# Attention of a fused attention and two-layer kernel rebuilt, with a third of a later matrix product moved in beside it

**Trace summary.** The page is one execution under the profiler, slowest core; times in us unless marked ns, Lnnn a source line. Parts: engine busy times, 40 slices in busy tenths (PEclk is TensorE's granted clock), DMA queues, the critical chain, the costliest instruction groups (busy, mean ns, idle before and its releaser), DMA issues.

```text
span 1115.9 us, 18776 instructions
## 1 busy us (share of the span) xinstructions
PE 1099.6 (99%) x6560; PEld 1029.4 (92%) x6560; DVE 541.4 (49%) x1312; ACT 428.3 (38%) x1087; POOL 215.9 (19%) x361
## 2 busy tenths in 40 slices
PE   6999999999999999999999999999999999999998
PEld 5888888889999999999999999999999999999997
DVE  7888888896852212122122256553433334343333
ACT  5999999983212212112122121232323223232222
POOL 6677777784001001001010000000000000000000
PEclk9999999999999999999999999999999999999999
DMA  6455555566432002020020034300101010010000
GB/s 157 123 142 135 130 138 136 140 178 188 127 95 85 1 10 76 1 87 1 1 85 1 1 113 132 115 19 1 57 1 57 1 41 16 0 56 0 29 1 29
DMA packets 107741, 75.46 MB, mean 68 GB/s; under 512 B 60768, under 2 KB 93536, under 8 KB 107680
## 3 DMA queue, kind: packets, MB, share of 16 engines
q1 hardware_dynamic: 107680, 74.62, 23.6%
HBM read 55.65 MB, written 18.95 MB: 67 GB/s over the span
## 4 chain that ended last, share of the span: by engine, by line
PE 97%; DVE 1%; SPq 1%; issue 1%; ACT 0%; DMA 0%; POOL 0%; DVEq 0%
PE ps L1133 20%; PE ps L1135 19%; PE ps L1134 19%; PE ps L1205 18%; PE ps L1060 6%; PE ps L1044 5%; PE ps L998 3%; PE ps L1019 2%; PE ps L1020 2%; PE ps L1001 1%; PE ps L1021 1%; PE ps L1027 1%; PE ps L1028 1%; SPq L326 0%; PE ps L1029 0%
## 5 line engine op out<-in xcount | busy, mean ns | idle before, releaser
L1205 PE MATMUL ps<-weights,hid 128*128 128x512 f32 x864 | 213.5, 391 | 0.7 <-DVE hid L767 0.7
L1205 PEld LDWEIGHTS ps<-weights,hid 128*128 128x128 f32 x864 | 160.7, 188 | 28.9 <-DVE hid L767 1.1
L1133 PE MATMUL ps<-acts_odd,weights 128*128 128x384 f32 x480 | 161.6, 337 | 0.8 <-issue 0.8
L1134 PE MATMUL ps<-acts_odd,weights 128*128 128x384 f32 x480 | 161.5, 336 | 0.0
L1133 PE MATMUL ps<-acts,weights 128*128 128x384 f32 x480 | 161.0, 335 | 0.4 <-DVE acts L767 0.4
L1135 PE MATMUL ps<-acts_odd,weights 128*128 128x384 f32 x480 | 161.4, 336 | 0.0
L1135 PE MATMUL ps<-acts,weights 128*128 128x384 f32 x480 | 161.0, 335 | 0.0
L1134 PE MATMUL ps<-acts,weights 128*128 128x384 f32 x480 | 160.7, 335 | 0.0
L916 DVE TENSOR_TENSOR probs<-ps,probs 128x384 f32<-128x384 f32 x72 | 40.1, 557 | 245.4 <-PE ps L1135 245.4
L767 DVE TENSOR_TENSOR hid<-probs,hid 128x384 fp32r<-128x384 f32 x168 | 94.1, 560 | 97.5 <-ACT hid L727 55.7
L933 DVE TENSOR_SCALAR probs<-probs 128x384 f32<-128x384 f32 x96 | 34.5, 360 | 179.6 <-ACT probs L725 179.6
(11 more groups left out here) (88 smaller groups left out, 1864.7 us busy)
## 6 DMA issues: line engine op xcount, KB each, us to landing
late<-cum_scratch SPq DMA_DIRECT2D x32, 288.0 KB, 3.4
x_scratch<-late SPq DMA_DIRECT2D x64, 144.0 KB, 2.4
stage<-in_moe_w_out_dram SPq DMA_DIRECT2D x28, 256.0 KB, 3.4
xraw<-x_scratch SPq DMA_DIRECT2D x6, 768.0 KB, 5.4
y_scratch<-probs SPq DMA_DIRECT2D x6, 768.0 KB, 4.2
xraw<-y_scratch SPq DMA_DIRECT2D x6, 768.0 KB, 5.5
raw<-in_q_dram SPq DMA_DIRECT2D x32, 128.0 KB, 2.4
raw<-in_k_dram SPq DMA_DIRECT2D x32, 128.0 KB, 2.5
```

The costliest lines, as they stand in the source:

```text
L1133: nc.tensor.matmul(o, w(0), x(0), start=start, stop=False)
L1134: nc.tensor.matmul(o, w(0), x(1), start=False, stop=False)
L1205: last = nc.tensor.matmul(o, hid[:, r, a, m * P:(m + 1) * P], weights[:, at:at + DM], start=u == 0 and a + w_lo == 0, stop=u == U2 - 1 and ...
```

**Starting point.**

- median of 3 runs: 1118.34 us (1117.37 to 1118.82)
- profiled execution, span: 1115.9 us
- TensorE matmul busy: 1099.6 us, 99%
- VectorE busy: 541.4 us, 49%
- ScalarE busy: 428.3 us, 38%
- GpSimd busy: 215.9 us, 19%
- chain that ended last: TensorE 97%
- granted TensorE clock, slices of the span: 9 tenths or more in all 40

**Reference program.**

```python
q, k, v: (4, 8, 576, 64); f: (4, 8, 576)                    # float32
scores = q @ k.T / 8 + cum[..., :, None] - cum[..., None, :]   # cum = cumsum(log f)
scores = where(above the diagonal, -1e9, scores)
x = (softmax(scores) @ v) -> (2304, 512)
x = (sigmoid(x @ w_gate) * (x @ w_val)) @ w_out              # 512 -> 1536 -> 512
h = x @ w_in                                                 # 512 -> 2048
out = where(h > 0, h, exp(h) - 1) @ w2_out                   # 2048 -> 512
```

**Change tried.** The 64-row tile of each head comes first, and the tiles are worked from the widest to the narrowest. q and k of a head lie side by side and are turned together in five transposes of float32; they are cut into high and low behind the turn, and a DMA copies k's high part to the other 64 partitions. The mask is added by GpSimd to the diagonal block of the decay row, and the matmuls that added it are gone. Probabilities are turned in blocks of 128 throughout. The value product (x @ w_val) of the first three token tiles is computed during attention: four products of three matmuls make one unit, and one such group stands in each of six places of a step, in steps 10 to 33. Its result goes to DRAM and is read back in the gated layer. Token tiles are now 512 wide, four and one of 256. The loops are written out. The diff below is cut; functions of the old kernel that go away are left out.

```diff
+    T = 512
     QT = 5
-    FULL = S // P
...
-    NT = TOK // T
-    TS = T // P
...
+    assert (B, H, S, D) == (4, 8, 576, 64) and (NK, U1, U2) == (4, 12, 16)
+    START = [0, 64, 192, 320, 448, 576]
+    ROWS = [64, 128, 128, 128, 128]
+    WIDTH = [64, 192, 320, 448, 576]
...
+    TILES = [(i * T, min(T, TOK - i * T)) for i in range((TOK + T - 1) // T)]
+    EARLY_TILES = 3
+    ORDER1 = [2, 0, 1, 4, 3]
+    ORDER2 = [2, 0, 1, 3, 4]
+    VISITS = [0, 1, 2] + ORDER1[1:]
+    FIRST1 = 2
+    FIRST2 = len(VISITS)
+    STEPS = NH + 2
+    GROUPS = 6
+    VAL_STEP = 10
+    N1 = U1 * len(ORDER1)
+    N_EARLY = U1 * EARLY_TILES
+    STORED = [ORDER1.index(t) for t in ORDER2]
...
+        def early_unit(g):
+            n, kk = divmod(g, NK)
+            return n, n // U1, n % U1, kk
+        def group_at(s, i):
+            g = GROUPS * (s - VAL_STEP) + i
+            return g if VAL_STEP <= s and 0 <= g < NK * N_EARLY else None
...
+            def double_k(h):
+                sp.wait_ge(s_qhi, 2 * h + 2)
+                sp.dma_start(k2[0:D, h % 2, 0, :].bitcast(F32), k2[D:2 * D, h % 2, 0, :].bitcast(F32)).then_inc(s_kdup[h % 2], 16)
...
+            def store_early(n):
+                tile, j = divmod(n, U1)
+                sp.wait_ge(s_ve, n + 1)
+                sp.dma_start(h_d[j, :, tile * T:(tile + 1) * T], gval[:, n % 2, :]).then_inc(s_vst[n % 2], 16)
+            def load_early(n):
+                t0, w = TILES[ORDER1[n // U1]]
+                need(sp, s_g, n - 1)
+                sp.dma_start(vbuf[:, n % 2, 0:w], h_d[n % U1, :, t0:t0 + w]).then_inc(s_vld[n % 2], 16)
...
+            def hide(h, t):
+                if t == QT - 1:
+                    pool.wait_ge(s_decay[h % 2], 16 * (h // 2) + 16)
                 else:
+                    pool.wait_ge(s_max, QT * h + nth(t + 1) + 1)
+                d = decay[0:ROWS[t], h % 2, START[t]:START[t + 1]]
+                nc.gpsimd.tensor_tensor(d, d, mask[0:ROWS[t], 0:ROWS[t]], ALU.add).then_inc(s_mask, 1)
...
+            def cut_v(h):
+                pool.wait_ge(s_rawv[h % 3], 32 * (h // 3) + 32)
+                need(pool, s_pv, h - 2)
+                nc.gpsimd.tensor_scalar(v2[:, h % 3, :, 0:D], rawv[:, h % 3], 1.0, 1.0, ALU.mult, ALU.mult
+                                        ).then_inc(s_vhi, 1)
+            def cut_v_lo(h):
                 pool.wait_ge(s_vhi, h + 1)
...
+            def qk_hi(h, a):
+                if a == 0:
+                    act.wait_ge(s_qt, h + 1)
+                    need(act, s_score, QT * (h - 1))
+                lanes = slice(a * D, (a + 1) * D)
+                dst = q2[lanes, h % 2, :] if a == 0 else k2[lanes, h % 2, 0, :]
+                nc.scalar.copy(dst, flat[lanes, Q_AT:Q_AT + S]).then_inc(s_qhi, 1)
...
+            def take_early(n):
+                act.wait_ge(s_early, n + 1)
+                need(act, s_vst[n % 2], 16 * (n // 2))
+                nc.scalar.copy(gval[:, n % 2, :], ps[:, n % 2, :]).then_inc(s_ve, 1)
...
+            def qk_lo(h, a):
+                dve.wait_ge(s_qhi, 2 * h + a + 1)
+                lanes = slice(a * D, (a + 1) * D)
+                if a == 0:
+                    cut_lo(q2[D:2 * D, h % 2, :], flat[lanes, Q_AT:Q_AT + S], q2[lanes, h % 2, :]
+                           ).then_inc(s_qlo, 1)
+                else:
+                    cut_lo(k2[0:D, h % 2, 1, :], flat[lanes, Q_AT:Q_AT + S], k2[lanes, h % 2, 0, :]
+                           ).then_inc(s_qlo, 1)
...
+            def qk_turn(h):
+                pe.wait_ge(s_raw[h % 3], 64 * (h // 3) + 64)
+                need(pe, s_qlo, 2 * h)
+                need(pe, s_o, h - 2)
+                for c in range(QT):
+                    both = raw[:, h % 3, c, :, :].rearrange("p a d -> p (a d)")
+                    last = nc.tensor.transpose(flat[:, Q_AT + c * P:Q_AT + (c + 1) * P], both, ident[:, :])
+                last.then_inc(s_qt, 1)
+            def scores(h, t):
+                if t == 4:
+                    pe.wait_ge(s_qlo, 2 * h + 2)
+                    pe.wait_ge(s_kdup[h % 2], 16 * (h // 2) + 16)
+                    need(pe, s_max, QT * h)
+                elif t in (3, 2):
+                    pe.wait_ge(s_max, QT * h + 1)
                 else:
+                    pe.wait_ge(s_max, QT * h + (3, 2)[t])
+                r = h % 2
+                q0 = START[t]
+                qs = q2[:, r, q0:q0 + P]
+                a, b = s_cols(t)
+                edges = [a, b] if t < 4 else [a, S_AT + 512, b]
+                for lo, hi in zip(edges, edges[1:]):
+                    o = flat[:, lo:hi]
+                    nc.tensor.matmul(o, qs, k2[:, r, 0, lo - a:hi - a], start=True, stop=False)
+                    last = nc.tensor.matmul(o, qs, k2[:, r, 1, lo - a:hi - a], start=False, stop=True)
+                last.then_inc(s_score, 1)
+            def turn(h, t):
+                need(pe, s_ptlo, {1: TURNS * h, 2: 0, 3: TURNS * h + 1, 4: TURNS * h + 3}[t])
+                if t == 1:
+                    pe.wait_ge(s_prob, QT * h + 1)
+                    nc.tensor.transpose(flat[:, t_at(1):t_at(1) + P], probs[:, h % 2, 0:P], ident[:, :])
+                pe.wait_ge(s_prob, QT * h + t + 1)
+                for kt in range(t + 1):
+                    c0 = PCOL[t] + (0 if kt == 0 else START[kt])
+                    o = t_at(t) + (64 + 192 * kt if t == 1 else kt * P)
+                    last = nc.tensor.transpose(flat[:, o:o + P], probs[:, h % 2, c0:c0 + P], ident[:, :])
+                last.then_inc(s_pt, 1)
+            def products(h):
+                pe.wait_ge(s_vlo, h + 1)
+                if h + 2 < NH:
+                    pe.wait_ge(s_qlo, 2 * h + 6)
                 else:
+                    pe.wait_ge(s_o, h)
+                pe.wait_ge(s_ptlo, TURNS * h + TURNS)
+                vs = v2[:, h % 3]
+                o = flat[:, Q_AT + 448:Q_AT + 512]
+                for a in range(2):
+                    nc.tensor.matmul(o, vs[:, 0, :], turned_probs(a, 0, 0, 64), start=a == 0, stop=a == 1)
+                for kt in range(QT):
+                    q0 = max(START[kt], 64)
+                    o = flat[:, Q_AT + 512 + q0 - 64:Q_AT + 512 + S - 64]
                     for a in range(2):
...
+            def up(o, block_, visit, kk):
+                w = tile_of(visit)[1]
+                return three(o, lambda lo: block_[:, lo, kk * P:(kk + 1) * P],
+                             lambda lo: halves_of(visit)[lo][:, kk, 0:w], kk == 0, kk == NK - 1)
+            def early(s, i):
+                g = group_at(s, i)
+                if g is None:
+                    return
+                n, tile, j, kk = early_unit(g)
+                if kk == 0:
+                    need(pe, s_ve, n - 1)
+                    if tile == 0:
+                        pe.wait_ge(s_wlo, j + 1)
+                if j == 0:
+                    pe.wait_ge(s_xlo, NK * tile + kk + 1)
+                last = up(ps[:, n % 2, :], wv[:, j], tile, kk)
+                if kk == NK - 1:
+                    last.then_inc(s_early, 1)
+            qk_turn(0)
+            for s in range(STEPS):
+                turned, scored, more = 1 <= s <= NH, s < NH, s + 1 < NH
+                if scored:
+                    scores(s, 4)
+                early(s, 0)
+                if s >= 2:
+                    products(s - 2)
+                early(s, 1)
+                if turned:
+                    turn(s - 1, 1)
+                if scored:
+                    scores(s, 3)
+                early(s, 2)
+                if more:
+                    qk_turn(s + 1)
+                if turned:
+                    turn(s - 1, 2)
+                early(s, 3)
+                if scored:
+                    scores(s, 2)
+                if turned:
+                    turn(s - 1, 3)
+                early(s, 4)
+                if scored:
+                    scores(s, 1)
+                    scores(s, 0)
+                early(s, 5)
+                if turned:
+                    turn(s - 1, 4)
+            def gate(ti, j):
+                n = U1 * ti + j
+                visit = FIRST1 + ti
+                if ti == 0:
+                    pe.wait_ge(s_wlo, C_GO + 2 * j + 1)
+                if j == 0:
+                    pe.wait_ge(s_xlo, NK * visit + NK)
+                if n >= 2:
+                    pe.wait_ge(s_g, n - 1)
+                else:
+                    pe.wait_ge(s_ve, N_EARLY - 1 + n)
                 for kk in range(NK):
+                    last = up(ps[:, n % 2, 0:tile_of(visit)[1]], gate_w(j), visit, kk)
+                last.then_inc(s_gate, 1)
+                if n >= N_EARLY:
+                    for kk in range(NK):
+                        last = up(ps[:, 2 + n % 2, 0:tile_of(visit)[1]], wv[:, j], visit, kk)
+                    last.then_inc(s_val, 1)
+            def down(ti, j):
+                n = U1 * ti + j
+                w = TILES[ORDER1[ti]][1]
+                if ti == 0:
```

(223 more changed lines are left out.)

1245 lines of the change are left out of this document (439 added, 806 removed).

**After the run.** New time over old: 1.143, so slower.

The changed kernel takes 1278.14 us (median, 1273.56 to 1280.93) where the kernel before took 1118.09 us, a ratio of 1.143 with a 95% interval of 1.140 to 1.145: 160 us slower. The profiled execution has a span of 1276.9 us.

The account below looks back on a forecast made before the run. TensorE was taken to bound both attention and layers. Layers lose 104 us, attention gains 57, so 47 us less, with 4 held back for waits: 1075 us predicted against 1118.09 before, range 1050 to 1105.

Parts of the forecast that it names:

- What leaves the layers: Layers behind attention: 98 us of value product leave and 512-wide tiles save 6 us counted, 104 us less together.
- The spacings: Time between matmul starts in the layers: 0.227 us at 512 columns, an estimated 0.121 at 256.
- the price of a step of attention: Attention, per head: 10.0 us by TensorE with inserted matmuls; without them about 7.6 us by ScalarE and GpSimd.
- waits of the new order: Whole kernel: 4 us held back from the 47 us gain for waits.
- The first ten steps: Attention ahead of the inserted matmuls: 7.6 us a step from ScalarE and GpSimd work, 76 us in all.
- The inserted matmuls: Attention steps 10 to 31: 18 value-product matmuls add 4.1 us to 5.9 us of TensorE work, 10.0 a step.
- the strongest way to the other side: Attention steps 10 to 31: chain through GpSimd's scaling adds to inserted matmuls, 12.5 us a step, 55 us more, 1126 us.

**Why the prediction was wrong.**

**Main cause.** The changed kernel is slower because the new order of instructions ties ScalarE, VectorE and TensorE into one loop of waits per head (high cut on ScalarE, low cut on VectorE, maxima, exponentials, next high cut, and at its end the products), and this loop, not the work of any one engine, sets the length of a step: 14.9 us a head in place of 7.56. Attention ends at 505 us instead of 257. With nothing changed but the place of three of VectorE's instructions in each step the kernel took 1224.4 us instead of 1278.1; with the order of VectorE, ScalarE and TensorE changed, and no work added or left out, 1194.9 us; with most reads of tokens from DRAM issued a step earlier as well, 1156.7 us. So 121 of the 160 us lie in order and in the time of issue, with what TensorE's clock gave back once the waits were shorter (1.00 instead of 0.88 from 165 to 330 us). That the order counts by itself shows in the steps without inserted matmuls: with three of VectorE's instructions moved they took 12.7 us instead of 14.9 at nearly the same clock.

**What leaves the layers** was forecast at 104 us and came to 87: behind attention the kernel before took 1116 - 257 = 859 us, the changed one 1277 - 505 = 772. (The 257 is good to some 4 us: in the kernel before, 24 matmuls of the gated layer stand among attention's last products, which end at 265.0 us; with those taken off, the layers gave back some 84.) The spacings held: in tiles of 512 matmuls start 0.23 us apart, and in the last tile, of 256 columns, 0.12 us apart as estimated. Of the missing 17 us, ten to twelve lie in the first gated tile, where a unit has 24 matmuls (24 x 0.227 = 5.4 us) and the read of its next gate weights comes round only every 522.50 - 515.80 = 6.7 us:

```profile
515.80 3.80 DMA stage<-in_moe_w_gate_dram
...
522.50 3.75 DMA stage<-in_moe_w_gate_dram
```

Here too it is a round of waits: the read of 3.8 us, GpSimd's high cut, VectorE's product in the gated layer, and SyncE's issue of the next read. TensorE is busy for 54.51 of 65 us there; its longest wait, 4.9 us, is ahead of the first down product. The rest of the 17 was not traced.

**The step that failed: the price of a step of attention.** The prediction took it as the larger of each engine's own work: 10.0 us by TensorE with inserted matmuls, 7.6 us without by ScalarE and GpSimd, and held back 4 us in all for waits of the new order. The sums of work were not far off (in the first ten steps ScalarE had 38.82 / 80 x 14.97 = 7.3 us of work a step, with 6.5 forecast, and GpSimd 6.8, with close to 7); what was wrong is that they bound the step. The waits, and the lower clock in them, were worth some 7.4 us a step in the first ten steps and 5.0 in the 22 behind them, about 180 us in place of 4. Once the order was changed and most tokens were read a step ahead, a step with inserted matmuls took 10.0 to 10.6 us undisturbed and 10.6 on average, near the forecast of 10.0; from 330.62 to 340.64 us, the length of a step, the chain then holds TensorE's work alone. In the order of the change it took 13.6 to 14.4 us undisturbed, and the average from the tenth step to the last was 15.0 us ((500.67 - 156.76) / 23). A full TensorE in the kernel before said that its order was good; it said nothing of a new one. The diff called for walking one step through the engines' lists of instructions.

On this the Trainium skill, "PSUM — Partial Sum Buffer", section "Engine vs sequencer instructions", says that the queues of ScalarE, VectorE and GpSimd are strictly first in, first out. By that rule a ready instruction behind a waiting one waits as well, and the trace agrees: maxima whose scores were ready at 87.8 us started at 90.98, behind three low cuts.

**The first ten steps** were to take 76 us together. Eight of them measured 14.97 us each ((156.76 - 37.02) / 8), about 150 us for ten, and even with the order changed and the tokens read ahead they took 12.9 us each. Here TensorE had no inserted matmuls, was busy for 52.13 of 80 us, and its granted clock was 0.70: much of this stretch ran at 1.2 GHz instead of 2.4, the products in 3.25 us instead of 1.76. The prediction had taken the full clock of the kernel before for granted. At the lower clock the products alone take 1.5 us a step more on the chain. The clock alone doesn't explain the step, though: from 189.25 to 202.88 us, with the products at 1.76 us, a step took 13.6 us, and with the 2.8 us that inserted matmuls have on its chain taken off, 10.8 are left against the 7.6 forecast.

**The inserted matmuls** (the value product of 1,536 of the 2,304 tokens, two thirds of it, or a third of the gate and value products together) were to cost 4.1 us a step, and the strongest way to the other side was a chain through GpSimd's scaling that adds to them, with 12.5 us a step and 1126 us (1130 with the 4 us held back counted in). Neither price came out. With 396 of the 432 inserted matmuls left out the changed kernel took 1291.9 us, 14 us more, and with order and reads mended 1201.4 us instead of 1156.7, 45 us more. In both runs TensorE's granted clock fell with them, from 0.88 to 0.71 and from 1.00 to 0.77 over the same 165 us, and the products, which stand in the loop, went from 1.77 to 3.25 us. So leaving the inserted matmuls out lowered the granted clock. The Trainium skill, "TensorE: Matmul & The Clock Gate", section "What's actually happening", says that the throttled state is the default and that activity releases it; the two pairs of windows agree. That the clock accounts for all of the 14 and 45 us is an inference: no run held the clock and took out the matmuls, nor were matmuls put into the first ten steps to raise it.

It doesn't follow that the inserted matmuls hid in waits. On the chain of the changed kernel from 165 to 330 us, by line (L979 to L981 are the inserted matmuls):

```profile
by line: issue 11.5%; PE ps L974 10.4%; PE ps L956 8.3%; DVE pt L745 7.3%; DVE probs L779 6.5%; PE ps L979 6.4%; ACT pt L624 5.9%; PE ps L980 5.3%; DMA xp<-x_scratch 5.2%; PE ps L981 5.0%; ACT probs L616 3.5%; PE ps L943 3.2%; PE ps L942 3.
```

They stand on it with 6.4 + 5.3 + 5.0 = 16.7% of 165 us, some 27 us or 2.4 to 2.5 us a step. So the strongest other way had it right that they add, in part, to a chain of waits; it had the chain wrong, as GpSimd's scaling has 1.1 us in that window, and it is the cuts, maxima and exponentials that carry it. With these matmuls left out other work took their place: over the same 165 us the ten products of each step (L974) have 17.7% of the chain in place of 10.4%, 12 us more, at the lower clock. How long a step would be without them at the full clock, no run shows.

**The mask on GpSimd** is not the cause in the changed kernel: with the five additions of each head left out the time was 1282.2 us, against 1278.1 us. GpSimd's waits for the maxima (36.0 us from 28 to 112 us, the longest entry of the list of waits) were waits of an engine that is almost wholly beside the loop. With the order changed and the tokens read ahead, the mask additions do stand on the chain (4.9% of the 165 us from 165 to 330, about 8 us); leaving them out there was not tried.

**What stays.** The best of these kernels, with the order changed and the tokens read ahead, is still 39 us above the one before. Its attention ends at 384 us where 314 was forecast; some 50 us of that are its first ten steps (about 129 us against 76). Whether more matmuls in them would bring the clock back was not tried.

**What to carry to other kernels.**

When a change rewrites the order of a software pipeline, the busy times of the old profile don't price the new step: write down for each engine its list for one step, follow a value through the lists until it comes back to the same instruction one step later, and add up the durations along the longest such round. Where the profile after shows every engine busy for half to two thirds of a step and the engines waiting for each other in turn, move instructions before taking work away: here the place of three VectorE instructions was worth 54 us, and 67 us of GpSimd's work nothing. Independent matmuls put into TensorE's order can cost less than nothing, even where some of them stand on the chain, if its clock falls without them. So a run that leaves work out doesn't price that work alone: look at the granted clock of both runs beside the time.

**What the runs showed of the hardware.**

In two pairs of kernels that differ in 396 matmuls alone, TensorE's granted clock from 165 to 330 us was higher with them: 0.88 against 0.71 (busy for 135.08 and 109.45 of 165 us), and 1.00 against 0.77 (155.91 and 119.31). The same ten products take 1.77 us in the one state and 3.25 us in the other, and leaving out about 90 us of matmuls made both kernels slower, by 14 and by 45 us. The busy time of a stretch doesn't tell its clock by itself: with three of VectorE's instructions moved, TensorE was busy for 131.56 of the same 165 us, less than the 135.08 of the changed kernel, and its clock was 1.00 against 0.88.
